# A far tile of 104 keys in a banded attention, and six loads of v per head pair

### What is the reference?

```python
# batch 2, 8 heads, sequence 768, head size 64, n_global 8, n_local 96
scores = scale * np.matmul(q, k.transpose(0, 1, 3, 2))
rel = pos[:, None] - pos[None, :]
is_global = pos[None, :] < n_global
is_local = (rel >= 0) & (rel < n_local)
keep = is_global | is_local
dist = np.where(is_global & ~is_local, n_local, abs(rel))
scores = np.where(keep, scores - slopes * dist, -1e9)
a = softmax(scores)
out = np.matmul(a, v)            # then the experts and the last block
```

### Which lines change?

The own tile comes first and its first 8 keys are the global ones; the far tile has 104 keys: the 96 before the own tile, then the own tile's real first 8. A query tile sees 232 keys in place of 256. The loads of q, k and v lay this out directly, and GpSimd's copies of v are gone. The far transposes and values use 104 rows and columns. The form is valid for windows up to 97 keys, before up to 121; other sizes take a general path, which is not run here.

```diff
-BAND = P - GCAP
-LCAP = BAND + 1
+PREV = 96
+LCAP = PREV + 1
+NEAR = PREV + GCAP
+KEYS = P + NEAR
...
+        def load_q(eng, r, b):
+            at = 2 * P * (b % STEPS_PAIR)
+            eng.dma_start(qk[b][:, 0:2 * P], heads_of(r)[:, at:at + 2 * P]).then_inc(qk_loaded[b], 16)
+        def load_own(eng, r, b):
+            at = 2 * P * (b % STEPS_PAIR)
+            if b % STEPS_PAIR < STEPS_PAIR - 1:
+                eng.dma_start(both_keys(b)[:, :, 0:P],
+                              heads_of(r)[:, KW + at:KW + at + 2 * P].rearrange("p (e c) -> p e c", e=2)
+                              ).then_inc(qk_loaded[b], 16)
+                return
+            eng.dma_start(both_keys(b)[:, :, GCAP:P],
+                          heads_of(r)[:, KT + at:KT + at + 2 * P].rearrange("p (e c) -> p e c", e=2)[:, :, GCAP:]
+                          ).then_inc(qk_loaded[b], 16)
+            eng.dma_start(both_keys(b)[:, :, 0:GCAP],
+                          heads_of(r)[:, KT:KT + GCAP].unsqueeze(1).to_broadcast([P, 2, GCAP])
+                          ).then_inc(qk_loaded[b], 16)
+        def load_near(eng, r, b):
+            at = 2 * P * (b % STEPS_PAIR)
+            if b % STEPS_PAIR == 0:
+                eng.dma_start(keys_at(b, 1)[:, P:], heads_of(r)[:, KT + P - PREV:KT + P + GCAP]
+                              ).then_inc(qk_loaded[b], 16)
+                return
+            eng.dma_start(both_keys(b)[:, :, P:KEYS],
+                          heads_of(r)[:, KT + at - PREV:KT + at - PREV + 2 * P].rearrange("p (e c) -> p e c", e=2)
+                          [:, :, 0:NEAR]).then_inc(qk_loaded[b], 16)
...
             def load_v(r, p):
                 for m in range(2):
-                    sp.dma_start(v_sb[:, p, m, W:W + QB, 0:D], v[bass.ds(2 * r + m, 1)].rearrange(
-                        "a (i p) d -> p (a i) d", p=P)).then_inc(v_loaded[p], 16)
...
+                    rows = v[bass.ds(2 * r + m, 1)]
+                    blocks = rows.rearrange("a (i p) d -> p (a i) d", p=P)
+                    sp.dma_start(v_sb[GCAP:, p, m, W:W + QB, 0:D], blocks[GCAP:]).then_inc(v_loaded[p], 16)
+                    sp.dma_start(v_sb[0:GCAP, p, m, W:W + QB, 0:D], blocks[0:GCAP, 0:1].to_broadcast([GCAP, QB, D])
+                                 ).then_inc(v_loaded[p], 16)
+                    near = rows[:, P - PREV:P - PREV + W * P].rearrange("a (i p) d -> p (a i) d", p=P)
+                    sp.dma_start(v_sb[0:NEAR, p, m, 0:W, 0:D], near[0:NEAR]).then_inc(v_loaded[p], 16)
...
-            def copy_windows(r, p):
-                pool.wait_ge(v_loaded[p], 32 * (r // 2) + 32)
-                nc.gpsimd.tensor_copy(v_sb[:, p, :, 1:W, :], v_sb[:, p, :, W + 1:2 * W, :]).then_inc(windows_copied, 1)
-                nc.gpsimd.tensor_copy(v_sb[0:GCAP, p, :, 1:W, :],
-                                      v_sb[0:GCAP, p, :, W:W + 1, :].to_broadcast([GCAP, 2, W - 1, DV])
-                                      ).then_inc(v_ready, 1)
...
+                    width = KEYS if i else P
+                    nc.tensor.matmul(score_bank(j, b, m, e)[:, 2 * e * P:2 * e * P + width],
+                                     qk[b][rows, e * P:(e + 1) * P], keys_at(b, e)[rows, 0:width], start=True, stop=True
+                                     ).then_inc(scored, 1)
...
+                    mm = nc.tensor.transpose(pT_ps[e][:, m * KEYS:m * KEYS + P], neg_s[:, slot_of_tile(b, e, m), 0:P],
+                                             ident[:, :])
+                    if i:
+                        mm = nc.tensor.transpose(pT_ps[e][0:NEAR, m * KEYS + P:(m + 1) * KEYS],
+                                                 neg_s[0:NEAR, slot_of_tile(b, e, m), P:KEYS], ident[0:NEAR, 0:NEAR])
...
+                    out = o_ps[:, m, i * DV:(i + 1) * DV]
+                    mm = nc.tensor.matmul(out, pT[c % 2][:, e, m * KEYS:m * KEYS + P], v_sb[:, p, m, W + i, :],
+                                          start=True, stop=(i == 0))
+                    if i:
+                        mm = nc.tensor.matmul(out[0:NEAR], pT[c % 2][0:NEAR, e, m * KEYS + P:(m + 1) * KEYS],
+                                              v_sb[0:NEAR, p, m, i - 1, :], start=False, stop=True)
```

More of the change, by code:

```diff
@@ L16 @@
 GCAP = 8
-BAND = P - GCAP
-LCAP = BAND + 1
+PREV = 96
+LCAP = PREV + 1
+NEAR = PREV + GCAP
+KEYS = P + NEAR
+assert KEYS % GCAP == 0
 MASKED = 1e30
@@ L175, in attention_experts_solu_kernel @@
         kpos = sb(att, "kpos", [P, GCAP], side="right")
-        isl = neg_s[:, 0:2, :].rearrange("p a b -> p (a b)")[:, 0:3 * P]
+        isl = neg_s[:, 0:2, :].rearrange("p a b -> p (a b)")[:, 0:KEYS + P]
         reach = sb(att, "reach", [P, GCAP], side="right")
@@ L347, in attention_experts_solu_kernel @@
         scale_ready = sem("scale_ready")
-        windows_copied = sem("windows_copied")
-        v_ready = sem("v_ready")
         scored = sem("scored")
@@ L428, in first_tiles_free @@
             for b in range(BL):
-                eng.wait_ge(qk_loaded[b], 32)
+                eng.wait_ge(qk_loaded[b], 16 * QK_LOADS[b % STEPS_PAIR])
             for p in range(2):
-                eng.wait_ge(v_loaded[p], 32)
+                eng.wait_ge(v_loaded[p], 16 * V_LOADS)
             eng.wait_ge(iota_ready, IOTAS)
@@ L443, in pair_at @@
             return (pair % HP) * T + (pair // HP) * S
-        IOTAS = 4
+        IOTAS = 5
+        QK_LOADS = (3, 3, 4)
+        V_LOADS = 6
         def begun(j, b):
@@ L470, in copied_columns @@
         def copied_columns(ap, b, e):
-            return ap.rearrange("p (m h c) -> p m h c", m=2, h=2)[:, :, 1, :] if b % STEPS_PAIR == 0 and e == 0 else ap
+            both = ap[:, 0:2 * KEYS]
+            return both.rearrange("p (m c) -> p m c", m=2)[:, :, 0:P] if b % STEPS_PAIR == 0 and e == 0 else both
         def before(j, b, steps):
@@ L500, in wait_copied, with keys_at, both_keys, heads_of @@
                 eng.wait_ge(copied_act, START + ACT_COPIES * j + 4 * pair + (e + 1 if k == 0 else k + 2))
+        KW, KT = QB * P, (QB + W) * P
+        def keys_at(b, e):
+            return qk[b][:, 2 * P * (e + 1):2 * P * (e + 1) + KEYS]
+        def both_keys(b):
+            return qk[b][:, 2 * P:].rearrange("p (e c) -> p e c", e=2)
+        def heads_of(r):
+            return qkW[bass.ds(2 * r, 2)].rearrange("a d s -> (a d) s")
+        def load_q(eng, r, b):
[23 more added lines that the diff above has]
+                          [:, :, 0:NEAR]).then_inc(qk_loaded[b], 16)
         block = base.enter_context(nc.Block())
@@ L509, in load_qk @@
             def load_qk(r, b):
[L510 to L519, removed]
+                load_q(sp, r, b)
+                load_own(sp, r, b)
+                load_near(sp, r, b)
             def load_v(r, p):
                 for m in range(2):
-                    sp.dma_start(v_sb[:, p, m, W:W + QB, 0:D], v[bass.ds(2 * r + m, 1)].rearrange(
-                        "a (i p) d -> p (a i) d", p=P)).then_inc(v_loaded[p], 16)
-            sp.dma_start(qk[0][:, 0:2 * P], qkW[0:2].rearrange("a d s -> (a d) s")[:, 0:2 * P]).then_inc(qk_loaded[0], 16)
+                    rows = v[bass.ds(2 * r + m, 1)]
[5 more added lines that the diff above has]
+                    sp.dma_start(v_sb[0:NEAR, p, m, 0:W, 0:D], near[0:NEAR]).then_inc(v_loaded[p], 16)
+            load_q(sp, 0, 0)
+            load_near(sp, 0, 0)
             for b in range(1, BL):
@@ L595, in _ @@
             nc.gpsimd.memset(ident[:, :], 0.0).then_inc(pool_step, 1)
-            for at, base in ((0, P), (P, 0), (2 * P, 0)):
-                nc.gpsimd.iota(dist[:, at:at + P].bitcast(I32), pattern=[[-1, P]], base=base, channel_multiplier=1
+            for at, end, first in ((0, GCAP, P), (GCAP, P, -GCAP), (P, KEYS, PREV), (KEYS, KEYS + P, 0)):
+                nc.gpsimd.iota(dist[:, at:end].bitcast(I32), pattern=[[-1, end - at]], base=first, channel_multiplier=1
                                ).then_inc(iota_ready, 1)
@@ L630, in _ @@
             pool.wait_ge(dist_ready, 1)
-            for cols in (slice(2 * P, 3 * P), slice(0, 2 * P)):
+            for cols in (slice(KEYS, KEYS + P), slice(0, KEYS)):
                 nc.gpsimd.tensor_scalar(bias[1][:, cols], dist[:, cols], factor[:, 1:2], 0.0, ALU.mult, ALU.add
@@ L698, in scale_bias @@
                 pool.wait_ge(biased, START + U * r - U)
+                pool.wait_ge(bias_ready, TWO * r)
                 pool.sem_inc(pool_waited, 1)
@@ L703, in scale_bias @@
                 for m in range(2):
-                    nc.gpsimd.tensor_scalar(bias[2 * slot + m][:, :], dist[:, :], scale[:, m:m + 1], 0.0,
+                    nc.gpsimd.tensor_scalar(bias[2 * slot + m][:, 0:KEYS + P], dist[:, 0:KEYS + P], scale[:, m:m + 1], 0.0,
                                             ALU.mult, ALU.add).then_inc(bias_ready, 1)
-            def copy_windows(r, p):
-                pool.wait_ge(v_loaded[p], 32 * (r // 2) + 32)
-                pool.sem_inc(pool_waited, 1)
```

(48 more changed lines are left out.)

### Where does the old version spend its time?

How to read it: one execution, slowest core, us unless ns; L and a number is a source line. 1 busy time by engine, 2 the same in 40 slices (tenths; PEclk the granted TensorE clock), 3 DMA queues, 4 the chain that set the end, 5 groups by cost and what they waited for, 6 DMA issues and landing times.

```text
span 734.9 us, 12604 instructions
## 1 busy us (share of the span) xinstructions
PE 731.3 (100%) x3992; PEld 650.4 (89%) x3992; DVE 511.4 (70%) x1029; ACT 223.9 (30%) x421; POOL 350.9 (48%) x395
## 2 busy tenths in 40 slices
PE   9999999999999999999999999999999999999998
PEld 7888899889998899988899988999888888888887
DVE  5777768766676765767767667676677758767772
ACT  5667742111111111111111211111114466433332
POOL 4558546436253362524526255261529986432400
PEclk9999999999999999999999999999999999999999
DMA  8835300100010000100001000000033000000001
GB/s 225 246 107 149 107 31 1 58 30 30 29 58 29 29 29 29 57 29 29 29 29 48 37 29 29 29 29 0 0 115 115 0 1 12 18 30 29 15 29 44
DMA packets 38228, 36.12 MB, mean 49 GB/s; under 512 B 14513, under 2 KB 31153, under 8 KB 38193
## 3 DMA queue, kind: packets, MB, share of 16 engines
q1 hardware_dynamic: 36448, 33.46, 14.4%
q10 hardware_dynamic: 1744, 2.23, 0.9%
HBM read 32.54 MB, written 3.15 MB: 49 GB/s over the span
## 4 chain that ended last, share of the span: by engine, by line
PE 100%; ACT 0%; issue 0%
PE y_ps L895 35%; PE p_ps L875 32%; PE o_ps L942 5%; PE pT_ps L923 3%; PE s_ps L913 3%; PE out_ps L1153 3%; PE out_ps L1151 3%; PE out_ps L1152 3%; PE up_ps L1123 3%; PE up_ps L1121 3%; PE up_ps L1122 3%; PE lnT_ps L1136 1%; PE xt_ps L953 1%; PE xr_ps L1036 1%; PE o_ps L1012 1%; PE out_ps L895 0%
## 5 line engine op out<-in xcount | busy, mean ns | idle before, releaser
L895 PE MATMUL y_ps<-w2s,hs 128*128 128x512 f32 x1140 | 265.3, 390 | 0.0
L895 PEld LDWEIGHTS y_ps<-w2s,hs 128*128 128x128 f32 x1140 | 213.4, 188 | 43.4 <-issue 0.3
L875 PE MATMUL p_ps<-xs,ws 128*128 128x384 f32 x1344 | 240.1, 335 | 0.0
L875 PEld LDWEIGHTS p_ps<-xs,ws 128*128 128x128 f32 x1344 | 234.5, 188 | 2.6
L1620 DVE SCALAR_TENSOR_TENSOR acc<-y_ps,pr,acc 128x512 f32<-128x512 f32 x178 | 133.0, 749 | 66.6 <-PE y_ps L895 62.4
L1233 ACT ACTIVATE hs<-hs_sum 128x384 fp32r<-128x384 f32 x128 | 67.2, 525 | 147.8 <-DVE hs_sum L1585 81.8
L1604 DVE SCALAR_TENSOR_TENSOR hs<-hs_sum,hs 128x384 fp32r<-128x384 f32 x128 | 93.4, 730 | 19.7 <-ACT hs L1233 19.5
L681 POOL CAST w2s<-raw_sum 128x1024 fp32r<-128x1024 f32 x16 | 16.6, 1039 | 172.5 <-PE y_ps L895 172.5
L1228 ACT ACTIVATE kept<-p_ps 128x384 f32<-128x384 f32 x32 | 15.8, 492 | 232.3 <-PE p_ps L875 232.3
L1246 ACT ACTIVATE neg_s<-neg_s,row 128x256 f32<-128x256 f32 (+1 forms) x96 | 42.0, 482 | 26.9 <-DVE row L1642 26.7
L1571 DVE TENSOR_TENSOR hs_sum<-p_ps,kept 128x384 f32<-128x384 f32 x32 | 17.9, 558 | 42.8 <-PE p_ps L875 42.5
(11 more groups left out here) (213 smaller groups left out, 1014.5 us busy)
## 6 DMA issues: line engine op xcount, KB each, us to landing
raw_sum<-in_w SPq DMA_DIRECT2D x28, 512.0 KB, 3.3
qk<-in_qkW SPq DMA_DIRECT2D x16, 256.0 KB, 3.4
qk<-in_qkW SPq DMA_DIRECT2D x31, 128.0 KB, 3.4
v_sb<-in_v SPq DMA_DIRECT2D x16, 192.0 KB, 3.2
out<-o_sb SPq DMA_DIRECT2D x11, 256.0 KB, 2.0
raw_sum<-in_w ACTq DMA_DIRECT2D x4, 512.0 KB, 5.9
raw_sum<-in_w_in SPq DMA_DIRECT2D x1, 2048.0 KB, 7.7
wout_lo_a_sum<-in_w_out SPq DMA_DIRECT2D x1, 1792.0 KB, 7.4
```

What stands on the lines that cost most here:

```text
L875: mm = nc.tensor.matmul(bank, ws[slot][:, w, part, kk, :], xs[:, 2 * bt + kk, x, part, :], start=(kk == 0 and w == 1 and x == 1), stop=(kk ...
L895: mm = nc.tensor.matmul(mixed_at(s, t), hs[ring][:, h, b, tok], w2s[slot][:, w, f, :], start=(f == 0 and h == 1 and w == 1), stop=(f == 1 ...
```

### How fast was the old version?

| | |
|---|---|
| median time | 736.83 us |
| span of the profiled execution | 734.9 us |
| attention stage | about the first 98 us |
| TensorE busy, whole span | 731.3 us (100%) |
| VectorE, ScalarE, GpSimd busy | 511.4, 223.9, 350.9 us |
| share of the chain that ended last on PE | 100% |
| DMA, mean | 49 GB/s; 38,228 packets, 36.12 MB |
| granted TensorE clock | full in every slice |

### Faster or slower?

The kernel now needs 0.9% more time.

| | before | changed |
|---|---|---|
| median time | 736.70 us (4 runs) | 743.59 us (4 runs) |
| range | 736.53 to 737.37 | 741.64 to 745.34 |
| ratio to before | | 1.009, 95% interval 1.0072 to 1.0108 |
| span of the profiled execution | 734.9 us | 741.8 us |
| DMA packets, whole span | 38,228 | 55,571 |

The kernel became 6.9 us slower. It was forecast at 735.6 us, in a range up to 739.0 us.

A forecast was written before the change was run, and what follows sets the result against it. The prediction took TensorE's back-to-back attention chain as the bound: 4.5 us gained, less 0.8 for normalising and 2.7 for the start stall, about 1 us gained; forecast 735.6 us, range 732.8 to 739.0.

The forecast's parts named there:

- narrow tiles: TensorE's attention matmuls: 232 key columns for 256 and 104-column far tiles save about 4.5 us together.
- VectorE's normalising: Values of a new pair wait for VectorE's unshortened chain: about 0.1 us lost at each of eight pairs, 0.8 us.
- a late start: First values: eight more load issues ahead, 4 us later less 1.5 us slack, stall TensorE 2.5 to 3 us.
- the later first loads should then keep up: After the stall before the first values, the remaining first loads were expected to cause no further loss; no size given.
- eight of half a microsecond: SyncE's loads of v, q and k: eight more issues ahead of the first values, about half a microsecond each.
- The strongest way to the other side: Many small packets make the first loads land 5 to 6 us late, no catching up: 739.0 us; no separate chance.
- The scores' term: Attention scores on TensorE: 232 for 256 columns saves some 9 ns on each of 160 records, 1.5 us.
- The transposes: Far-tile transposes on TensorE: weights load 9 ns sooner and streaming is 9 ns less; 80 transposes give 1.5 us.
- The values: Value matmuls on TensorE: a 104-column far tile loads its weights 9 ns sooner; 160 records give 1.5 us.
- GpSimd's copies were rightly called free: GpSimd's window copies, 1.2 us a pair, go, but nothing on the path waits for them: no gain counted.

### Why was the prediction wrong?

The forecast was 735.6 us: 4.5 us gained by narrow tiles, 0.8 us given back to VectorE's normalising and 2.7 us to a late start. (From the 736.8 us of the kernel before these terms give 735.8.) The kernel took 743.6 us, against 736.7 us before.

**The main cause of the measured outcome is the loads.** The change makes the loads of q, k and v many and small: 42,216 packets in the first 100 us in place of 24,986, 32,224 of them under 512 bytes, and SyncE issues 34 loads before it enters its loop over the later heads, in place of 18. So v is late twice, TensorE stands idle for it for 6.5 us, and after the longer pause it works at half its clock, from 39.2 to about 45.7 us. Runs show it from both sides. The kernel before, with wide tiles but v loaded by the six loads per pair, took 743.8 us: that is as large a loss, without the change to the tiles. And the changed kernel with q, k and v laid out in memory so that one or two large loads bring them, more bytes but 9,402 packets, took 732.55 us. With v alone in large loads it took 734.9 us, with q and k alone 739.0 us. So the loads cost 743.6 - 732.6 = 11 us, of which v's are the larger part, and the tiles gain about 4.

The 11 us can be added up from the profiled run of the changed kernel, as an estimate: 6.5 us of waits for v, 1.1 us of waits for q and k, and 3.2 us for the stretch from 39.2 to 45.7 us, where TensorE did half the work of the full clock; together 10.8 us. (The kernel with large loads waited 0.6 us for q and k itself.)

**The step that failed: "the later first loads should then keep up".** The prediction let the loads cost one stall, before the first values, and took everything after it as caught up. The first stall was sized about right: 2.5 to 3 us were forecast, and the first values run at 12.24 us in place of 10.53, with a wait of 1.7 to 2 us. But the backlog went on. SyncE was done with these first loads at 18.8 us in place of 10.7: 16 issues more at the half microsecond that the prediction itself used. It asked for the q and k of the second round of four heads from 20.1 us on in place of 12.0, by 16 loads in place of 10 before the v, and for that v from 30.4 us on in place of 19.4, by six loads in place of two, of which three took 1.0 to 1.7 us each to issue while 1.5 MB of expert weights, asked for by ScalarE at 23.7 to 25.6 us, shared the engines. The last of them landed at 39 us for values that ran at 32.4 us before. By the chain the changed kernel is 6.8 us behind there, at the next pair 9.4 us (53.16 against 43.79 us), because TensorE then ran at 1.2 GHz, and at the experts' first matmul 6.7 us (100.79 against 94.12). The kernel before had slack in that stretch (its DMA engines were 19% busy at 28 to 32 us), and the backlog took more than it.

**Two quantities set the landing, and only one was counted, for a part of the loads.** The prediction counted issues, eight of half a microsecond (its list gives seven; the trace has the eighth, the far keys of the first group), and stopped at the first values. In the changed kernel the chain of work that ended last, followed back from TensorE's second stall, is these issues: from 0.74 us to the last v at 35.80 us SyncE issues one load after another, and that last load lands 3.15 us later, no slower than a v load of the kernel before (median 3.2 us). What was not counted is what the DMA engines move when they are full of small packets: from 8 to 12 us, at a DMA share (the mean busy share of the 16 engines, as the profile has it) of 1.03 to 1.16, 412 GB/s with everything in large loads, 315 in the kernel before and 221 in the changed one. That limit shows by itself where the issues were early. With q and k in large loads v was issued some 9 us sooner and its last load took 8.6 us to land; that kernel took 739.0 us, and 733.2 us once the three weight loads were also moved a round later, which on the kernel before changed nothing (736.85 us). Full engines also lengthen issues, so the two feed each other. The Trainium skill, "DMA: Bandwidth & Descriptors", section "Why small descriptors are slow (HBM only)", says that each packet has a fixed overhead inside the engine, which weighs most on small ones; the traces here agree in direction, with 221 GB/s against 412 at full engines. The far tiles of v after the first two pairs are at most a part of it: without them 741.1 us. The strongest way to the other side that the prediction named, small packets that land late "with no catching up", was the right mechanism, but with 739.0 us it was too cheap: it had neither the second stall nor the clock.

**The gain of the narrow tiles was right, a little low.** The scores' term of 1.5 us holds: eight records take 0.98 us for 1.06, or 1.6 us over 160. The transposes gain 0.06 us per four far ones, 80 of them 1.2 us for 1.5. The values gain more: 0.14 us per eight far records, 17 ns each and not 9, so 160 records give 2.8 us for 1.5. In sum 5.6 us for 4.5.

**The loss to VectorE's normalising was right in kind.** TensorE's value matmuls waited 1.3 us in three places, where it was 0.7 us before. One of VectorE's sums for x stands ahead of the normalising; behind it that wait was gone, for 732.7 us in place of 733.2, a difference that the intervals do not resolve. With large loads the net gain was 736.8 - 732.55 = 4.2 us, near the 4.5 - 0.8 = 3.7 us of the prediction, in part by luck: the tiles gained 1.1 us more than forecast, and 1.4 us went in place of 0.8, of which 0.6 us in waits for q and k.

**GpSimd's copies were rightly called free.** Two copies of 0.6 us per pair, for which TensorE never waited, were traded for work on SyncE and on the DMA engines, which were already at a share of 0.70 to 1.16 in every 4 us from 4 to 28 us.

What stays open: how the loss divides between the number of issues and the packets, since every layout that cured it took away both, and the run with four issues of v per pair in place of six (744.8 us) lost its profiled time to the low clock. The loads of v also cover 120, 8 and 104 partitions where the large ones cover all 128, and no run changed that alone. How much the low clock costs differs from run to run: the runs of the changed kernel spread over 3.7 us, those with large loads over 0.4 us, and no run held the clock up under the same stalls. Asking for v sooner in the loop (743.7 us) is open too, since its profiled run fell to the low clock before the place where it should have helped. The kernel before was not run with large loads; its value matmuls never wait for a load, so little of the 4.2 us should be theirs.

### What carries over to other kernels?

Before work is moved from an idle engine to the DMA queues, read the DMA share of every stretch, not a mean over the span: the page before had 49 GB/s over the span, and 315 GB/s with full engines at 8 to 12 us. Count issues, packets and bytes, and carry the count of issues on past the first stall, to the place where the same queue must deliver next; look at what else is asked for there. If a tile needs rows in another order, lay them out that way in memory once, if that can be had outside the timed kernel, so that a load has long runs; and price a stall of several microseconds on TensorE with the clock that it may lose.

### What did the runs show of the hardware?

TensorE's clock fell after short pauses in some runs, and could come back late. With v asked for earlier in the loop, the values at 12.09 us began after 1.3 us without a matmul that the trace puts down to v; the granted clock was 0.54 at 12 to 16 us, and stayed at 0.50, the 1.2 GHz level, up to about 36 us, although TensorE was busy for nearly all of every 4 us. In the changed kernel a wait of 1.73 us at the same place left the clock at 1.00, and one of 4.78 us took it to 0.50 for 40 to 44 us only. The Trainium skill, "TensorE: Matmul & The Clock Gate", section "What's actually happening", says that the clock is low by default and that activity releases the throttle; in the run with the early v some 24 us of busy TensorE did not release it, and there the measurement decides.

Issuing a load can itself be slow, most of all when the DMA engines are full. In the changed kernel SyncE's issue of the small load of the global rows took 0.28 us at 40.7 us (DMA share 0.51) and 1.12 us at 31.0 us (share 1.12); with q and k in large loads it took up to 2.45 us, at 4.8 us (share 1.08). The rule is loose: at 12 us it took 0.41 us beside a share of 0.99, and at 34.6 us 0.96 us beside 0.64.

The DMA engines can be equally full and move very different amounts. From 8 to 12 us 412 GB/s were moved with q, k and v in large loads, 315 in the kernel before and 221 in the changed kernel, at shares of 1.03, 1.16 and 1.04.
